# Row flags made on GpSimd from the maxima, a one-instruction divisor on VectorE, and V's high part made on GpSimd

**Profiler page.** How to read it: one execution, slowest core, us unless ns; L and a number is a source line. 1 busy time by engine, 2 the same in 40 slices (tenths; PEclk the granted TensorE clock), 3 DMA queues, 4 the chain that set the end, 5 groups by cost and what they waited for, 6 DMA issues and landing times.

```text
span 1062.4 us, 12990 instructions
## 1 busy us (share of the span) xinstructions
PE 1021.9 (96%) x4976; PEld 862.6 (81%) x4976; DVE 493.2 (46%) x789; ACT 391.6 (37%) x726; POOL 463.1 (44%) x437
## 2 busy tenths in 40 slices
PE   1899999999999999999999999999999999999998
PEld 0688888888988888888888888888888888888887
DVE  2899999999422222222222222222275334243342
ACT  1688888888320311202022030210225315052240
POOL 0578888886110153351523516234115417054250
PEclk9999999999999999999999999999999999999999
DMA  2844444440230001111011110111101201101002
GB/s 59 223 121 128 127 110 115 120 115 13 99 130 10 27 13 40 40 40 40 0 40 40 40 40 2 38 40 41 40 2 39 80 1 40 40 1 40 1 21 99
DMA packets 27859, 59.94 MB, mean 56 GB/s; under 512 B 3734, under 2 KB 5910, under 8 KB 27670
## 3 DMA queue, kind: packets, MB, share of 16 engines
q1 hardware_dynamic: 27798, 59.11, 18.8%
HBM read 38.24 MB, written 3.17 MB: 39 GB/s over the span
## 4 chain that ended last, share of the span: by engine, by line
PE 76%; DVE 17%; DMA 3%; issue 1%; ACT 1%; POOL 1%; SPq 0%; ACTq 0%
PE psum L442 74%; DVE row_negmax L650 6%; DVE probsT_lo L663 6%; DMA probs<-in_qT 2%; DVE qm_ops L639 1%; DVE attn_raw L672 1%; DVE row_inverse L581 1%; DMA k_ops<-kq_raw 1%; PE psum L511 1%; DMA kq_raw<-in_qT 1%; DVE row_weight L658 1%; ACT probs L786 0%; POOL kq_raw L863 0%; PE psum L498 0%; DVE row_inverse L583 0%
## 5 line engine op out<-in xcount | busy, mean ns | idle before, releaser
L442 PE MATMUL psum<-x_hi,w_hi 128*128 128x512 f32 (+1 forms) x592 | 227.1, 384 | 0.0
L442 PE MATMUL psum<-x_hi,w_lo 128*128 128x512 f32 (+1 forms) x592 | 226.9, 383 | 0.0
L442 PE MATMUL psum<-x_lo,w_hi 128*128 128x512 f32 (+1 forms) x592 | 226.9, 383 | 0.0
L845 POOL TENSOR_TENSOR w_lo<-w_raw,w_hi 128x512 fp32r<-128x512 f32 x96 | 123.1, 1288 | 221.7 <-ACT w_hi L755 221.7
L825 ACT ACTIVATE h_hi<-psum 128x512 fp32r<-128x512 f32 (+1 forms) x92 | 54.2, 589 | 390.6 <-PE psum L442 390.6
L688 DVE SCALAR_TENSOR_TENSOR h_lo<-psum,h_hi 128x512 fp32r<-128x512 f32 (+1 forms) x92 | 62.6, 680 | 187.5 <-ACT h_hi L825 187.5
L442 PE MATMUL psum<-h_hi,w_hi 128*128 128x512 f32 x384 | 149.4, 389 | 0.0
L442 PE MATMUL psum<-h_lo,w_hi 128*128 128x512 f32 x384 | 149.4, 389 | 0.0
L442 PE MATMUL psum<-h_hi,w_lo 128*128 128x512 f32 x384 | 149.4, 389 | 0.0
L908 POOL TENSOR_TENSOR acc<-acc,tmp 128x512 f32<-128x512 f32 x72 | 93.2, 1294 | 119.2 <-DVE tmp L708 119.2
L442 PEld LDWEIGHTS psum<-x_hi,w_hi 128*128 128x128 f32 x592 | 111.2, 188 | 21.8
(11 more groups left out here) (75 smaller groups left out, 1483.1 us busy)
## 6 DMA issues: line engine op xcount, KB each, us to landing
w_raw<-in_w SPq DMA_DIRECT2D x16, 1024.0 KB, 5.1
w_raw<-in_w_in SPq DMA_DIRECT2D x4, 1024.0 KB, 5.0
w_raw<-in_w_out SPq DMA_DIRECT2D x4, 1024.0 KB, 5.2
v_raw<-in_v SPq DMA_DIRECT2D x16, 192.0 KB, 2.5
gate<-gate_dram SPq DMA_DIRECT2D x1, 3072.0 KB, 9.5
out<-acc SPq DMA_DIRECT2D x12, 256.0 KB, 2.0
kq_raw<-in_kT SPq DMA_DIRECT2D x15, 192.0 KB, 3.1
kq_raw<-in_qT SPq DMA_DIRECT2D x15, 192.0 KB, 3.4
```

Of the source, the lines that this page charges most:

```text
L442: made = e.matmul(psum[:, bank, 0:width], left, right, start=t == 0 and n == 0, stop=t == MT - 1 and n == 2)
L845: e.tensor_tensor(w_lo[:, u % 2, t, :], w_raw[:, u % 2, t, :], w_hi[:, u % 2, t, :].bitcast(F32), ALU.subtract).then_inc(w_low_done, 1)
```

**Timings so far.**

| | before |
|---|---|
| time, median of 3 | 1065.04 us (1065.0 to 1066.66) |
| profiled execution, time | 1064.21 us |
| profiled execution, span | 1062.4 us |
| TensorE busy (share of the span) | 1021.9 us (96%) |
| VectorE busy | 493.2 us (46%) |
| ScalarE busy | 391.6 us (37%) |
| GpSimd busy | 463.1 us (44%) |
| chain that ended last | TensorE 76%, VectorE 17%, DMA 3% |

**Task.**

```python
mask = q_bucket[:, :, :, None] == k_bucket[:, :, None, :]
scores = scale * np.matmul(q, k.transpose(0, 1, 3, 2))
scores = np.where(mask, scores, -1000000000.0)
scores = scores - np.max(scores, axis=-1, keepdims=True)
attn = np.exp(scores)
attn = attn / (np.sum(attn, axis=-1, keepdims=True) + 1e-09)
out = np.matmul(attn, v)
...
out += p[:, e:e + 1] * (np.maximum(x @ w1[e], 0.0) @ w2[e])   # four experts
...
h = x @ w_in
g = np.where(h >= 1, h, np.where(h <= -1, 0.0, (h + 1) ** 2 / 4))
return g @ w_out
```

**Change tried.** Let a row's negated maximum be m; m is at least 2^39 where no key matched. GpSimd now computes two flags per row from m alone: 2^100 or 0 into `row_divisor`, and 1/768 or 0 into `row_even`. VectorE makes the divisor max(sum + 1e-9, flag) in one instruction, and its reciprocal is the weight. The stage that made the weight on VectorE is gone. The copy that rounds V to its high part runs on GpSimd in place of ScalarE.

```diff
         for i in range(0, STEPS, HQ):
+            at(i + 2.9, "flag_rows", i)
             at(i + 3.42, "invert", i)
-            at(i + 4.04, "weigh", i)
...
 (VectorE)
                 e.wait_ge(exp_done, i + HQ)
-                e.tensor_scalar(row_inverse[:, rows], row_sum[:, rows], 1e-9, None, ALU.add).then_inc(sums_inverted, 1)
+
+                e.wait_ge(rows_flagged, 2 * (i // HQ) + 1)
+                e.scalar_tensor_tensor(out=row_divisor[:, rows], in0=row_sum[:, rows], scalar=1e-9, in1=row_divisor[:, rows],
+                                       op0=ALU.add, op1=ALU.max).then_inc(sums_inverted, 1)
                 e.wait_ge(sums_inverted, 2 * (i // HQ) + 1)
-                e.reciprocal(row_inverse[:, rows], row_inverse[:, rows]).then_inc(sums_inverted, 1)
+                e.reciprocal(row_weight[:, rows], row_divisor[:, rows]).then_inc(sums_inverted, 1)
...
-                elif stage == "weigh":
-                    i = key[0]
-                    rows = slice(i, i + HQ)
-                    e.wait_ge(sums_inverted, 2 * (i // HQ) + 2)
-                    e.scalar_tensor_tensor(out=row_weight[:, rows], in0=row_negmax[:, rows], scalar=BIG / 2, in1=row_inverse[:, rows],
-                                           op0=ALU.is_lt, op1=ALU.mult).then_inc(weights_done, 1)
...
 (ScalarE)
-                elif stage == "high_v":
-                    h = key[0]
-                    e.wait_ge(v_loaded, 16 * (h + 1))
-                    if h >= 2:
-                        e.wait_ge(attended, PARTS * (2 * (h - 2) + 2))
-                    e.activation(v_ops[:, h % 2, :, 0:D], v_raw[:], ACT.Copy).then_inc(v_high_done, 1)
...
 (GpSimd)
+                elif stage == "high_v":
+                    h = key[0]
+                    e.wait_ge(v_loaded, 16 * (h + 1))
+                    if h >= 2:
+                        e.wait_ge(attended, PARTS * (2 * (h - 2) + 2))
+                    e.tensor_copy(v_ops[:, h % 2, :, 0:D], v_raw[:]).then_inc(v_high_done, 1)
...
-                elif stage == "weigh":
+                elif stage == "flag_rows":
                     i = key[0]
-                    e.wait_ge(weights_done, i // HQ + 1)
-                    e.tensor_scalar(row_even[:, i:i + HQ], row_weight[:, i:i + HQ], 0.0, 1.0 / S, ALU.is_equal,
-                                    ALU.mult).then_inc(even_done, 1)
+                    e.wait_ge(negmax_done, i + HQ)
+                    e.tensor_scalar(row_divisor[:, i:i + HQ], row_negmax[:, i:i + HQ], BIG / 2, HUGE, ALU.is_ge,
+                                    ALU.mult).then_inc(rows_flagged, 1)
+                    e.tensor_scalar(row_even[:, i:i + HQ], row_negmax[:, i:i + HQ], BIG / 2, 1.0 / S, ALU.is_ge,
+                                    ALU.mult).then_inc(rows_flagged, 1)
                 elif stage == "normalise":
                     i = key[0]
-                    e.wait_ge(even_done, i // HQ + 1)
+                    e.wait_ge(rows_flagged, 2 * (i // HQ) + 2)
+                    e.wait_ge(sums_inverted, 2 * (i // HQ) + 2)
```

More of the change, by code:

```diff
@@ L14 @@
 BIG = 2.0 ** 40
+HUGE = 2.0 ** 100
 def build(nc, qT, kT, v, proj, domain_probs, w1, w2, w_in, w_out, identity, flip, gate_dram, out):
@@ L201, in build @@
         row_sum = sb("row_sum", [P, STEPS])
-        row_inverse = sb("row_inverse", [P, STEPS])
+        row_divisor = sb("row_divisor", [P, STEPS])
         row_weight = sb("row_weight", [P, STEPS])
@@ L255, in build @@
         sums_inverted = semaphore("sums_inverted")
-        weights_done = semaphore("weights_done")
         turned_low = semaphore("turned_low")
@@ L274, in build @@
         x_high_done = semaphore("x_high_done")
-        v_high_done = semaphore("v_high_done")
         w_high_done = semaphore("w_high_done")
@@ L284, in build @@
         mask_rows_done = semaphore("mask_rows_done")
-        even_done = semaphore("even_done")
+        rows_flagged = semaphore("rows_flagged")
         normed = semaphore("normed")
         x_low_done = semaphore("x_low_done")
+        v_high_done = semaphore("v_high_done")
         v_low_done = semaphore("v_low_done")
```

**Estimate beforehand.** The prediction took VectorE to set the pace in attention. Removing the weight gave -7.3 us and late flags +2.4 us, in sum -4.9 us, so 1060.2 us; range 1055.0 to 1066.5 us.

**After the run.** Run time went up by 0.8%.

The changed kernel takes 1072.34 us (median of 4 runs, 1071.87 to 1074.52) against 1065.02 us for the kernel before beside it: ratio 1.008, 95% interval 1.0064 to 1.0095. It is slower; the medians are 7.3 us apart. The profiled execution took 1072.74 us, its span is 1070.9 us.

What follows compares the result with a forecast made beforehand.

Steps and rivals of the forecast that it cites:

- VectorE sets the pace in attention: Attention stage, 100 to 200 us: VectorE busy 98.27 of 100 us, with the chain of waits over it nearly throughout.
- The flags come late in the second group of a head, at 0.15 us for each of 16 heads, 2.4 us: GpSimd's order, second group: first flag at about 162.5, divisor could start at 162.26; 2.4 us charged in all.
- The forecast's slower rival: GpSimd late for both groups: 32 divisors wait 0.4 us each, 12.8 against 7.3, giving 1070.5 us; chance of slower 0.14.
- Nothing further follows from such a wait: Attention stage: for late flags the prediction charged only 0.15 us per head and named no further effect.
- VectorE's saving of 7.3 us arrives at the end: Weight instruction, 228 ns in 32 groups, leaves VectorE: 7.3 us; what attention saves should reach the end in full.
- its length had been forecast as unchanged: Addition at L581, mean 536 ns: becomes a two-operand form of the same size, its apparent wait for GpSimd unchanged.
- GpSimd's total fits: GpSimd per head: about 1 us added to 12.7 of about 14.8 us, most waits for the weight lost, so it fits.
- Taking V's high part off ScalarE is worth nothing by itself: ScalarE's copy of V's high part, 525 ns a head, is off the chain, so its leaving gains nothing alone.

**Why the prediction was wrong.**

The change made the kernel slower by 0.8% (0.64% to 0.95%) where 1060.2 us, 0.5% faster, had been forecast. **The main cause is a new wait: VectorE's divisor needs a flag from GpSimd, and in the second half of nearly every head that flag stands behind long GpSimd instructions.** In the trace after, VectorE waited for it 17.4 us in 16 waits, up to 2.5 us each. With that read taken away alone, GpSimd's work and order unchanged, the kernel took 1064.71 us, ratio 1.0003 to the kernel before.

- *VectorE sets the pace in attention.* Right for the kernel before (98.27 of 100 us busy), and the reason why a wait on it costs so much: between 66 and 250 us the profile shows it waiting for no other engine.
- *The flags come late in the second group of a head, at 0.15 us for each of 16 heads, 2.4 us.* This is the step that failed. The place was right: 15 of the 16 waits stand there, the other in a first group. The size was not: 17.4 us, 1.1 us on average. The charge was half of what its own working gives: V's low part ends at 161.8, the copy of 0.5 us and a flag of 0.24 us end at 162.54, and the divisor would start at 162.26, so 0.28 us. That head's divisor waited 0.45 us in the trace after. And the estimate was taken from one head, whose flag had a normalisation and the two parts of V in front of it. In other heads a split of expert weights (1.29 us) or the low part of the attention output (1.00 us) stands there too. At 115 to 119 us both did, and the flag began at 119.39, when VectorE had been idle since about 117.2. The trace of the kernel before already showed this head:

```profile
115.74 1.30 POOL L845 TENSOR_TENSOR w_lo<-w_raw,w_hi 128x512 fp32r<-128x512 f32 x1
...
117.00 1.01 POOL L892 TENSOR_TENSOR x_lo<-attn_raw,x_hi 128x384 fp32r<-128x384 f32 x1
117.27 0.77 DVE L581 TENSOR_SCALAR row_inverse<-row_sum 128x3 f32<-128x3 f32 x1
...
117.97 0.99 POOL L874 TENSOR_TENSOR v_ops<-v_raw,v_ops 128x384 fp32r<-128x384 f32 x1
```

V's low part ended there at 118.96. With the same 0.5 and 0.24 us behind it the flag would be ready at about 119.70, 2.43 us after 117.27; 2.54 us were measured. The forecast's slower rival, flags late for both groups by 0.4 us each and 1070.5 us, lay outside its own range; the runs show one group late, by more. With V's two parts put behind the flags, and nothing else changed, the waits fell to 4.3 us and the time to 1065.84 us.

- *Nothing further follows from such a wait.* This was left unsaid, and is wrong. TensorE got its work late, and after it had been busy for only 0.23 of 2 us its granted clock fell to 0.50. Two groups of three steps held such a stretch. Counted from when VectorE was free for the group's divisor to the start of the next group's, they took 10.7 and 10.0 us, against 7.4 each before. A group in which VectorE waited as long as in the second (1.79 against 1.70 us), with no low clock, took 8.4 against 7.1. By that comparison the clock added at most some 1.3 us each time (2.6 - 1.3), an estimate from one pair, in which TensorE's own wait also differed (1.27 against 1.79 us); the rest goes with the wait itself. Ten executions of the kernel with V's high part back on ScalarE differ by as much: five with a mean granted clock of 1.000 took 1063.28 to 1064.55 us, five at 0.995 to 0.998 took 1065.55 to 1068.61 us, and the medians of the two fives are 2.8 us apart. Whether the latter also waited longer is not known.
- *VectorE's saving of 7.3 us arrives at the end.* Wrong as well, and hidden by the wait. The addition shrank too, though its length had been forecast as unchanged: between 100 and 300 us addition and weight together took 17.5 us, and the new divisor 6.0, or 8.0 without the wait for the flag. So VectorE saved more than was forecast. But with the wait away the kernel was only as fast as before.
- *GpSimd's total fits.* It still had idle time, but its added work, spread through the attention stage, took the saving. Without the wait GpSimd was busy 165.85 of the 184 us between 66 and 250 us, 154.37 before, and TensorE waited there 3.7 us for probabilities and 2.3 us for mask rows where it had waited 0.4 and 0.2. With V's high part back on ScalarE as well, the ratio was 0.9986; with the flag for the divisor also left out, so that GpSimd did no more than before the change, 0.9962, 4.0 us faster. These three kernels don't drive the weight of unmatched rows to zero, so they show what the parts cost and are no versions to use.
- *Taking V's high part off ScalarE is worth nothing by itself.* Borne out: moved alone it gave 1065.3 us, ratio 1.0006 (0.9996 to 1.0016). The large loss needs both: the flags without the copy (1.0014) and the copy without the flags (1.0006) lie near the kernel before, both together at 1.008.

It stays open why the kernel with no wait, V's high part on ScalarE and one flag gains 4.0 us and not more: VectorE is busy 484.5 us there against 493.2 before, 8.7 us less. Between 100 and 200 us VectorE is still busy 97.11 us and TensorE 97.94; no run shows what takes the rest. Nor does a run tell how much of the 4.0 us comes from VectorE's missing instruction and how much from GpSimd, which no longer waits for the weight.

**What to carry to other kernels.**

An instruction taken from the engine that sets the pace can be worth nothing if its replacement waits for another engine's queue; before moving the producer, read for every head, not for one, what stands in front of it in that queue at the moment when the consumer wants it. A short instruction that a pacing engine waits for belongs ahead of the long ones on its own engine: that order alone took the waits here from 17.4 to 4.3 us. And idle time on an engine that is busy 86 of 100 us is not room for any amount of work: one copy per head, added alone, cost nothing that could be told, but with 11.5 us added from 66 to 250 us a saving of 6.5 us on the pacing engine was lost.

**What the hardware showed beyond that.**

Additions of 128x3 elements on VectorE took from 158 to 936 ns in the kernel before. One that began at 117.27 took 0.77 us and ended at 118.04, when a GpSimd instruction that had begun at 117.00 and took 1.01 us ended (118.01); the divisor that a flag had just released, with only another short flag running on GpSimd, took 0.18 us. The reciprocal of as many elements did not vary: 175 to 178 ns in all 32 cases, also at 118.08, inside a GpSimd instruction that ran from 117.97 to 118.96. The Trainium skill's page "GPSIMD Engine Reference" (8. Key points) says that GpSimd shares its SBUF interfaces with VectorE and that VectorE instructions in a 2-port mode or with two SBUF inputs contend with it. The addition reads one tile, and no run here shows the mode of either instruction, so the lengths do not decide whether this is that contention.

TensorE's clock does not follow the length of a single wait. In the changed kernel it fell to 0.50 after a wait of 1.79 us of the attention products (199.48 us), and stayed at 1.00 after one of 1.27 us (152.88 us). With V's high part back on ScalarE it stayed at 1.00 after a longer one, 2.04 us (122.08 us), and fell to 0.50 after two shorter ones close together, 1.59 and 0.96 us (64.60 and 66.54 us). With the wait for the flag taken away it stayed at 1.00 throughout the attention stage.
